# Fused attention and two MLPs: where the split weight factors of the second MLP are made, and in which buffers

**Profile.** How to read it: one execution, slowest core, us unless ns; L and a number is a source line. 1 busy time by engine, 2 the same in 40 slices (tenths; PEclk the granted TensorE clock), 3 DMA queues, 4 the chain that set the end, 5 groups by cost and what they waited for, 6 DMA issues and landing times.

```text
span 1183.4 us, 18770 instructions
## 1 busy us (share of the span) xinstructions
PE 1142.9 (97%) x5808; PEld 923.0 (78%) x5808; DVE 838.1 (71%) x1700; ACT 717.6 (61%) x1486; POOL 521.1 (44%) x561
## 2 busy tenths in 40 slices
PE   6889999999999999999999979999999999999997
PEld 4668888887788887788877767888888888888886
DVE  6676677788788878876778983457954579644755
ACT  5767777777777777777755543355623456344542
POOL 5478855555466555555533321551015520055300
PEclk9999999999999999999999998999999999999999
DMA  5544435455455536543345465678787677977676
GB/s 139 131 104 110 110 84 157 134 159 151 125 161 155 169 103 167 155 145 102 124 169 196 161 210 176 195 192 259 212 223 218 194 232 216 249 212 194 188 195 134
DMA packets 273485, 198.56 MB, mean 168 GB/s; under 512 B 158561, under 2 KB 197601, under 8 KB 273377
## 3 DMA queue, kind: packets, MB, share of 16 engines
q1 hardware_dynamic: 273376, 197.28, 59.4%
HBM read 155.26 MB, written 41.94 MB: 167 GB/s over the span
## 4 chain that ended last, share of the span: by engine, by line
PE 86%; DVE 5%; ACT 4%; issue 3%; DMA 1%; POOL 0%; SPq 0%; ACTq 0%; DVEq 0%; POOLq 0%
PE psum L905 7%; PE psum L884 6%; PE psum L906 6%; PE psum L907 6%; PE psum L756 6%; PE psum L886 6%; PE psum L885 6%; PE psum L774 6%; PE psum L758 6%; PE psum L757 6%; PE psum L776 6%; PE psum L775 6%; PE psum L845 3%; PE psum L809 3%; PE psum L830 3%
## 5 line engine op out<-in xcount | busy, mean ns | idle before, releaser
L653 POOL TENSOR_SCALAR w_out_hi<-w_out_raw 128x512 fp32r<-128x512 f32 x96 | 68.3, 711 | 259.4 <-PE psum L776 258.6
L1154 ACT CAST part<-block 128x512 fp32r<-128x512 f32 x168 | 103.1, 621 | 95.9 <-PE psum L907 82.5
L774 PE MATMUL psum<-g_hi,w_out_hi 128*128 128x512 f32 x384 | 157.7, 411 | 2.6 <-DVE y_stage L1497 1.4
L756 PE MATMUL psum<-x_parts,w_in_hi 128*128 128x512 f32 x384 | 151.0, 393 | 9.0 <-ACT hs L1061 8.4
L1487 DVE TENSOR_TENSOR part<-block,part 128x512 fp32r<-128x512 f32 x168 | 125.7, 770 | 44.9 <-ACT part L1154 44.2
L726 POOL TENSOR_TENSOR block<-block 128x512 f32<-128x512 f32 x24 | 31.0, 1293 | 276.9 <-ACT block L1116 276.9
L668 POOL TENSOR_SCALAR probs<-probs,row_inv 128x232 f32<-128x232 f32 (+1 forms) x192 | 139.9, 745 | 27.2 <-DVE row_inv L1338 27.2
L776 PE MATMUL psum<-g_hi,w_out_lo 128*128 128x512 f32 x384 | 150.4, 392 | 0.0
L775 PE MATMUL psum<-g_lo,w_out_hi 128*128 128x512 f32 x384 | 149.9, 390 | 0.0
L758 PE MATMUL psum<-x_parts,w_in_lo 128*128 128x512 f32 x384 | 149.7, 390 | 0.0
L757 PE MATMUL psum<-x_parts,w_in_hi 128*128 128x512 f32 x384 | 149.6, 389 | 0.0
(11 more groups left out here) (105 smaller groups left out, 2447.5 us busy)
## 6 DMA issues: line engine op xcount, KB each, us to landing
part<-w_dram SPq DMA_DIRECT2D x336, 256.0 KB, 3.0
w_dram<-y_stage SPq DMA_DIRECT2D x112, 256.0 KB, 2.4
w_out_raw<-in_moe_w_out_dram SPq DMA_DIRECT2D x96, 256.0 KB, 2.9
vals<-in_v_dram SPq DMA_DIRECT2D x80, 112.0 KB
w_stage<-in_moe_w_in_dram SPq DMA_DIRECT2D x32, 256.0 KB, 3.2
y_dram<-y_stage SPq DMA_DIRECT2D x24, 256.0 KB, 3.6
block<-y_dram SPq DMA_DIRECT2D x24, 256.0 KB, 4.0
out_dram<-block SPq DMA_DIRECT2D x96, 64.0 KB, 2.4
```

The costliest lines, as they stand in the source:

```text
L756: pe.matmul(to, hi, x[:, 0, c], start=(c == 0), stop=False)
L774: pe.matmul(to, hi, g_hi[:, F % 3], start=one, stop=False)
```

**Old kernel.**

- time, median: 1184.3 us
- the profiled execution: time, span: 1185.25 us, 1183.4 us
- PE busy: 1142.9 us (97%)
- DVE, ACT, POOL busy: 838.1, 717.6, 521.1 us
- chain that ended last: PE 86%, DVE 5%, ACT 4%, issue 3%, DMA 1%
- longest wait of a matmul: L884 for ACT L1106, 6.5 us, once
- PE waits at L756 for ACT L1061: 8.4 us in 9 waits
- granted TensorE clock, whole span: 0.996

**Task.**

```python
batch, n_heads, seq, head_dim = (4, 8, 768, 64)
n_tokens, d_model, d_ff = (3072, 512, 2048)
# attention: softmax(scale * q k^T + bias, masked to |window| < n_local or key < n_global) @ v
# first MLP
h = x @ w_in
g = h * np.cos(h)
y = g @ w_out
# second MLP
h = np.maximum(y @ w2_in, 0.0)
out = h * h @ w2_out
```

**Modification.** Factors are made in pairs 6 to 37, in every one of them, 3 or 4 in each; before, they were made in six of every eight pairs from 6 to 46 (none in p mod 8 = 7 or 0, but for p = 40). A pair with p mod 8 = 0 takes three factors (numbers 0 to 2 of a group) and the one after it four (numbers 3 to 6); the others take 4 and 3 in turn. There are seven staging slots: the four quarters of `y_stage`, block 102 and two new ones, `slot_5` and `slot_6`. Their room comes from `hs` and `act_a`, which have three buffers instead of four. In SyncE's program `store` of a tile now stands ahead of the factors' stores, and `load_y(0, 0)` stands later in pair 38.

```diff
-    for n, p in enumerate(p for p in range(6, 47) if p % 8 in range(1, 7) or p == 40):
-        MADE_IN[p] = range(count, count + 4 - n % 2)
-        count += 4 - n % 2
+    for p in range(6, 38):
+        MADE_IN[p] = range(count, count + (7 - count % 7 if count % 7 else 3 if p % 8 == 0 else 4))
+        count = MADE_IN[p].stop
...
-            hs = sb("hs", [P, 4, NT], F32, lay)
+            hs = sb("hs", [P, 3, NT], F32, lay)
+            slot_5 = sb("slot_5", [P, NT], F32, lay)
...
-            act_a = sb("act_a", [P, 4, NT], F32, lay)
+            act_a = sb("act_a", [P, 3, NT], F32, lay)
+            slot_6 = sb("slot_6", [P, NT], F32, lay)
...
         def a_made(u):
-            return y_stage[:, u % 4].rearrange("p (a n) -> p a n", a=2)
+            slot = u % 7
+            to = y_stage[:, slot] if slot < 4 else (blocks[102], slot_5, slot_6)[slot - 4][:]
+            return to.rearrange("p (a n) -> p a n", a=2)
+
+        def slot_free(eng, u, tiles):
+            if u % 7 < 4 and tiles > 0:
+                eng.wait_ge(y_stored[u % 7], 16 * tiles)
+            if u >= 7:
+                eng.wait_ge(w2_stored[u % 7], 16 * (u // 7))
...
-                if p == 38:
-                    load_y(0, 0, window)
...
+                if s == 0 and i > 0:
+                    store(i - 1)
                 if p == min(MADE_IN):
                     load_w2(0)
                 for u in MADE_IN.get(p - 1, ()):
                     if u % 7 == 4 and u // 7 + 1 < 2 * FOLDS:
                         load_w2(u // 7 + 1)
                     store_w2(u)
-                if s == 0 and i > 0:
-                    store(i - 1)
                 if F + 5 < STEPS:
                     load_w_out(F + 5)
+                if p == 38:
+                    load_y(0, 0, window)
...
             def front(F):
                 act.wait_ge(hidden_ready, F + 1)
-                if F >= 4:
-                    act.wait_ge(gated, F - 3)
-                if F >= 4:
-                    act.wait_ge(g_lo_ready, F - 3)
+                if F >= 3:
+                    act.wait_ge(gated, F - 2)
+                    act.wait_ge(g_lo_ready, F - 2)
...
                 else:
                     act.wait_ge(g_lo_ready, STEPS)
+                    for slot in (5, 6):
+                        act.wait_ge(w2_stored[slot], 16 * 2 * FOLDS)
```

More of the change, by code:

```diff
@@ L190, in build @@
             w_out_lo = sb("w_out_lo", [P, 3, DM], F32R, lay)
-            hs = sb("hs", [P, 4, NT], F32, lay)
+            hs = sb("hs", [P, 3, NT], F32, lay)
+            slot_5 = sb("slot_5", [P, NT], F32, lay)
             turns = sb("turns", [P, NT], F32, lay)
-            act_a = sb("act_a", [P, 4, NT], F32, lay)
+            with ExitStack() as masks:
+                works = sb("works", [P, 5 * WB], F32, masks)
+            act_a = sb("act_a", [P, 3, NT], F32, lay)
+            slot_6 = sb("slot_6", [P, NT], F32, lay)
             g_hi = sb("g_hi", [P, 3, NT], F32R, lay)
@@ L231, in a_made @@
         def a_made(u):
-            return y_stage[:, u % 4].rearrange("p (a n) -> p a n", a=2)
-        works = act_a[:].rearrange("p a n -> p (a n)")
+            slot = u % 7
[6 more added lines that the diff above has]
+                eng.wait_ge(w2_stored[u % 7], 16 * (u // 7))
         rel, col, dist, keep, mask = (works[:, WB * n:WB * (n + 1)] for n in range(5))
@@ L306, in build @@
         w2_split = sem("w2_split")
-        w2_stored = [sem(f"w2_stored{i}") for i in range(4)]
+        w2_stored = [sem(f"w2_stored{i}") for i in range(7)]
         ring_loaded = [sem(f"ring_loaded{i}") for i in range(SLOTS)]
@@ L453, in store_w2 @@
                 sp.wait_ge(w2_split, u + 1)
-                sp.dma_start(w2_dram[n // FOLDS, n % FOLDS, A_MADE[m][0]], a_made(u)).then_inc(w2_stored[u % 4], 16)
+                sp.dma_start(w2_dram[n // FOLDS, n % FOLDS, A_MADE[m][0]], a_made(u)).then_inc(w2_stored[u % 7], 16)
             def load_ring(m):
@@ L461, in load_ring @@
                     u = 7 * (FOLDS * down + i) + A_POS[k]
-                    sp.wait_ge(w2_stored[u % 4], 16 * (u // 4 + 1))
+                    sp.wait_ge(w2_stored[u % 7], 16 * (u // 7 + 1))
                 if m < SLOTS:
@@ L490, in load_y @@
                         sp.wait_ge(n, 64)
+                if t == 0:
+                    sp.wait_ge(w2_stored[4], 16 * 2 * FOLDS)
                 for h in range(2):
@@ L717, in make_t @@
                 if t == 0 and i == FOLDS - 2:
-                    for c in range(KC):
-                        pool.wait_ge(w2_stored[c], 16 * (14 * FOLDS // KC))
-                        pool.wait_ge(y_stored[c], 16 * TILES)
+                    for slot in range(KC):
+                        pool.wait_ge(w2_stored[slot], 16 * 2 * FOLDS)
+                        pool.wait_ge(y_stored[slot], 16 * TILES)
                 if t > 0 and i == FOLDS - 2:
@@ L1054, in front @@
                 act.wait_ge(hidden_ready, F + 1)
-                if F >= 4:
-                    act.wait_ge(gated, F - 3)
-                if F >= 4:
-                    act.wait_ge(g_lo_ready, F - 3)
-                act.activation(act_a[:, F % 4], psum[:, hidden_bank(F)], ACT.Identity, bias=quarter[:, 0:1],
+                if F >= 3:
+                    act.wait_ge(gated, F - 2)
+                    act.wait_ge(g_lo_ready, F - 2)
+                act.activation(act_a[:, F % 3], psum[:, hidden_bank(F)], ACT.Identity, bias=quarter[:, 0:1],
                                scale=INV_TWO_PI).then_inc(turns_ready, 1)
-                act.copy(hs[:, F % 4], psum[:, hidden_bank(F)]).then_inc(h_copied, 1)
+                act.copy(hs[:, F % 3], psum[:, hidden_bank(F)]).then_inc(h_copied, 1)
             def sine(F):
                 act.wait_ge(angle_ready, F + 1)
-                act.activation(act_a[:, F % 4], act_a[:, F % 4], ACT.Sin, scale=TWO_PI).then_inc(cos_ready, 1)
+                act.activation(act_a[:, F % 3], act_a[:, F % 3], ACT.Sin, scale=TWO_PI).then_inc(cos_ready, 1)
             def round_g(F):
@@ L1070, in round_g @@
                     act.wait_ge(down_done, KC * (F - 2))
-                act.copy(g_hi[:, F % 3], act_a[:, F % 4]).then_inc(g_hi_ready, 1)
+                act.copy(g_hi[:, F % 3], act_a[:, F % 3]).then_inc(g_hi_ready, 1)
             def round_b(t, v):
@@ L1093, in round_a @@
                     act.wait_ge(w2_loaded, 32 * (n + 1))
[L1094 to L1097, removed]
+                    slot_free(act, u, tiles)
                 act.copy(hi, lo if op else a_blocks[:, one]).then_inc(w2_hi_ready, 1)
@@ L1161, in copy_out @@
                     if (u := made_before(8 * (i + 1))) > c:
-                        act.wait_ge(w2_stored[c], 16 * ((u - c + 3) // 4))
+                        act.wait_ge(w2_stored[c], 16 * ((u - c + 6) // 7))
                     act.copy(y_stage[:, c], psum[:, c]).then_inc(out_copied[0], 1)
@@ L1357, in angle @@
             def angle(F):
-                a = act_a[:, F % 4]
+                a = act_a[:, F % 3]
                 dve.wait_ge(turns_ready, F + 1)
@@ L1366, in gate @@
             def gate(F):
-                h, a = hs[:, F % 4], act_a[:, F % 4]
+                h, a = hs[:, F % 3], act_a[:, F % 3]
                 dve.wait_ge(cos_ready, F + 1)
@@ L1372, in low_g @@
                 dve.wait_ge(g_hi_ready, F + 1)
-                dve.tensor_tensor(g_lo[:, F % 3], act_a[:, F % 4], g_hi[:, F % 3].bitcast(F32), ALU.subtract).then_inc(g_lo_ready, 1)
+                dve.tensor_tensor(g_lo[:, F % 3], act_a[:, F % 3], g_hi[:, F % 3].bitcast(F32), ALU.subtract).then_inc(g_lo_ready, 1)
             def sum_b(t, v):
@@ L1395, in sum_a @@
                 dve.wait_ge(w2_loaded, 32 * (n + 1))
[L1396 to L1399, removed]
+                slot_free(dve, u, tiles)
                 if m > 4:
@@ L1495, in copy_out @@
                     if (u := made_before(8 * (i + 1))) > c:
-                        dve.wait_ge(w2_stored[c], 16 * ((u - c + 3) // 4))
+                        dve.wait_ge(w2_stored[c], 16 * ((u - c + 6) // 7))
                     dve.tensor_copy(y_stage[:, c], psum[:, c]).then_inc(out_copied[1], 1)
```

**Effect.** The edit saved 1.0% of the run time.

The kernel after takes 1172.23 us (median of 4 runs, 1171.84 to 1174.45), the kernel before 1184.68 us on the same chips (4 runs): a ratio of 0.9896, 95% interval 0.9883 to 0.9908, or 12.3 us less.

What follows compares the result with a forecast made beforehand. The prediction took TensorE to bound the kernel almost everywhere. From 1184.3 us it subtracted 10.5 us of gain and added 1 us of cost, giving 1174.8 us, range 1170.5 to 1181.

Steps and rivals of the forecast that it cites:

- 10.5 us of gain: Pairs 40 to 47: nearly all of 6.4 us at the end, less about 1, plus some 5 of the other 6.7.
- 1 us of cost: Fuller tile starts, late raw-weight fetches and the three buffers' demand for a low part of g, together 1 us.
- 6.4 us of stop: Largest single loss, at the end: PE busy for only 8.46 of the last 14.90 us; nearly all expected back.
- the last low part of g: At the end: work expected to keep about 1 us of the 6.4 us from coming back.
- The named cause: At the end: ScalarE's first-product copy follows the last factors' rounding, which waits for a 2.62 us store, then the sum.
- 5 us back: Pairs 40 to 47: some 5 of the 6.7 us lost apart from the end was expected to return.
- 6.7 us of loss: Stretches from 611 to 710.9 us: PE's loss there other than the 6.4 us at the end.
- The 28 factors: Pairs 40 to 47: the last weight factors, which VectorE was said to carry there beside the input-side sums.
- The low parts: One late pair: VectorE's low parts of four factors stood on the chain for 2.85 us, ahead of g's.
- fuller tile starts: First pair of each tile gets three factors: about 1.3 us of low parts and 1 us of roundings, said to fit.
- late fetches of raw weights: Pairs 10, 18, 26, 34: fetched only behind factor 3's store, so VectorE can stall a microsecond or two at pair's end.
- 1.3 us of low parts: First pair of a tile: estimated added low-part work, said to fit in, judged from pair 16's VectorE at 10.49 us.

**Why the prediction was right, and where its terms were off.**

It forecast 1174.8 us (1170.5 to 1181); 1172.2 us were measured, a ratio of 0.9896 (0.9883 to 0.9908). A pair is one of the 48 steps of the first MLP, two hidden blocks each; the first fold of the second MLP follows pair 46. The main cause is that no weight factor is made in the last pairs of the first MLP any more, where the input-side factors are made too and the first fold follows. In the traces this gives 6.3 us in pairs 40 to 46 and 8.0 us at the first fold, and 1.1 us are lost in pairs 8 to 39. The prediction had 10.5 us of gain against 1 us of cost: both terms of the gain came out larger, so the total fell 2.6 us below the forecast. With the factors back in their old pairs, but with six staging slots, the three buffers and the new order of stores kept, the kernel took 1183.8 us, a ratio of 0.999 (0.9981 to 1.0) to before: that is what shows the placing to be the cause.

**The stop at the first fold: mechanism mostly right, size too small.** The prediction took 6.4 us of stop, less 1 us for the last low part of g: 5.4 us. The stretch from the first fold to the second fell from 25.27 to 17.27 us, so 8.0 us. The term it left out is the clock: right behind the stop PE worked for 5.48 us at a granted clock of 0.50, its lower level of 1.2 GHz, and the chain of waits, had it been read a line further, shows matmuls at 0.43 us where 0.23 is usual:

```profile
710.92 0.77 PE psum L884
711.68 0.43 PE psum L885
712.11 0.43 PE psum L886
...
716.94 0.23 PE psum L886
```

That is about 2.7 us; and of the stop 0.3 us were left, not 1. These two would make 8.8 us with the 5.4; 0.5 us went into a wait inside the fold that the kernel before does not have, and the kernel after is busy there a little longer.

The named cause, ScalarE's copy of the first product standing behind the last roundings, which wait for a slot's store and then for the sum, is real but not the whole. PE stopped at 704.46 us. The last rounding ended 3.0 us later, and then ScalarE's program had a gap of 2.8 us before the copy, which the prediction passed over (the chain shows it as 3.08 us of "issue" ahead of the copy). The slot's store counted for little: its two waits were 0.3 us each, and with six slots and no such wait the stop was 6.3 us. What made the roundings late was mostly VectorE, which came to the last sums 4.8 us after the fold had begun. With three factors alone put back in pair 46 it came to them after 2.3 us, the last rounding ended just as PE stopped, PE waited 2.9 us, nearly all of it the gap and the copy, the clock did not fall in that execution, and the kernel took 1174.5 us. The gap itself was not removed by any run; in the kernel after ScalarE stands idle for 2.2 us at the same place, but it begins earlier against the fold, and PE waits only 0.3 us.

**Pairs 40 to 46: size nearly right, reason only half right.** The prediction expected 5 us back because VectorE was busy for up to 11.46 of 12 us. 6.3 us came back. (Its 6.7 us of loss were counted from 611 us; pair 40 starts at 619.16, and 1.0 us of them lies in pair 39. The 28 factors it names are 24 made in pairs 40 to 46 and the four that pair 39 finishes. The low parts stand on the chain for 2.85 us in two pairs, 39 and 42, not in one.) But with 21 factors put back in pairs 40 to 45 (1179.3 us), cutting VectorE's work on them shortened these pairs by only 2.1 of the 6.2 us that these factors and a longer pair 40 had added, nearly all of it in pairs 44 to 46. Moving ScalarE's rounding of the input-side factor ahead of its three or four weight roundings, with all work kept, shortened them by 3.3 us, 2.7 of it in pairs 41 to 43 and none in pair 44, and the kernel took 1174.8 us; VectorE's busy time there stayed at 73.55 us against 74.06. So the larger cause is an order: 1.0 to 1.3 us of roundings stood in ScalarE's program ahead of the one result that VectorE, also in order, waits for before the next angle. Cutting both engines' late work gave back 5.0 of 6.2 us. The shares in the kernel before can differ somewhat: there pair 44 took 11.58 us and pair 40 took 12.76, in the run with 21 factors 12.44 and 12.19.

**What it costs: the sum right, in part by luck, and the place wrong.** The prediction put 1 us on fuller tile starts and on late fetches of raw weights in pairs 10, 18, 26 and 34. The traces show 1.1 us lost in pairs 8 to 39, all of it at the starts of tiles. Pair 8 went from 14.04 to 14.29 us and pair 9 from 14.03 to 14.17, pairs 24, 25, 32 and 33 likewise by 0.13 to 0.25 us, while pairs 10, 18 and 34 did not grow and pair 26 did not either. In pair 8 VectorE is now busy for 13.68 of 14.29 us against 10.88 of 14.04: three instructions more and 2.8 us, where the prediction had 1.3 us of low parts that fit in. The late fetch cost nothing that shows. That the sum still came out near 1 us is because one part was put too low and the other too high. The three buffers cost little at most: with them and the old pairs, pairs 40 to 46 were 0.03 us longer.

**What it did not see.** Pair 39 takes 12.05 us as before, though it has no roundings to wait for any more. Its first `round_b` waits 1.3 us for y, which SyncE now fetches behind the stores of the last factors (timeline of ScalarE, kernel after):

```profile
613.64 0.58 ACT L1074 COPY hs<-psum 128x512 f32<-128x512 f32 x1
615.52 0.62 ACT L1097 CAST part<-block 128x512 fp32r<-128x512 f32 x1 [1.31 <-DMA block<-y_dram]
```

In every run that made no factor in pair 37 the fetch was issued earlier and pair 39 took 10.95 us, but pair 40 then took 12.2 us and not 11.69, PE waiting longer for VectorE's copy of an output bank at the tile's end (0.9 us against 0.4, with three factors in pair 46). So the late fetch gives back about 0.6 us of the gain, not the whole 1.1.

**What to carry to other kernels.**

A high busy share of an engine beside an idle TensorE is not yet the cause: read the chain through one period, and look for work that stands ahead of the one result that another in-order engine waits for. Moving that result ahead can give much of what removing the work gives; here, with 21 factors in the late pairs, two moved lines shortened seven pairs by 3.3 of the 6.2 us that they had grown. Read every row of the chain before a stop, the ones called "issue" too: 2.8 of the 6.5 us were such a row. Price a stop of TensorE with the slower clock that may follow it, by the granted clock of the next few microseconds. And do not expect parts to add: three factors in the last pair made a stop of 2.9 us, 21 in the six pairs before it one of 1.4, both together one of 6.3.

**What the hardware showed that was not expected.**

- How long TensorE stops does not by itself tell whether its clock falls. A stop of 6.5 us was followed by 5.5 us at a clock of 0.50; with a stop of 2.9 us, in one execution with three factors in pair 46, the clock stayed at 1.00. But waits of only 2.0 us stood ahead of two other half-clock stretches of 3.4 us: one that ended at 50.46 us, ahead of 51.23, in the profiled execution of the kernel after, and one that ended at 719.22, ahead of 719.32, in that with 21 late factors. Each moves a run by some 1.7 us, as much as these experiments try to tell.
- Where ScalarE's program passes from the pairs to the folds, it stands idle for 2.0 to 3.1 us in all eight traces (2.78 us before, 3.08 with six slots, 2.21 with three late factors). In these three no wait accounts for it; in the others, as in the kernel after (2.18 us), the profile names another engine, so a part of it may be a wait. At this place the program leaves a runtime branch, past the general path's code. The Trainium skill, "Runtime: NRT & Kernel Launch", section "Instruction fetch mechanics", says that a taken branch to code outside the window already fetched stalls the engine. The gap fits that, but no run here isolates it.
- The same VectorE subtraction of 128x512 took 0.69 us alone and 1.59 us when GpSimd's split of `w_out` ran beside it. Of the 24 of them in the kernel before (L1382), the four that overlapped GpSimd's subtraction (L655) took 1.59 to 1.60 us and the twenty others 0.68 to 0.69.
